# Banded attention by head parity from the first tile on, and the last three subs of the first layer in two wider tiles

## The chip, the cores and the metric

The kernel runs on one core of one Trainium2 chip. The metric is the device time of one execution in microseconds. The kernel before took 940.04 us, the median of 3 runs (939.25 to 941.61).

## The reference, cut to what matters

```python
def _attn_ref(q, k, v):                       # 4 batches, 8 heads, 576 positions, 64 wide
    q_d = q.reshape(B, H, Sd, 4, D).mean(axis=3)      # the same for k and v
    out_up = np.repeat(sm_attn(q_d, k_d, v_d), 4, axis=2)
    mask = np.abs(pos[:, None] - pos[None, :]) < 4    # a band of 7 keys
    scores = np.where(mask, scale * q @ k.T, -1e9)
    out_local = softmax(scores) @ v
    return out_up + out_local
def _moe_ref(x, w_in, w_out, s, b):           # x [2304, 512], w_in [512, 2048], w_out [2048, 512]
    r = np.maximum(x @ w_in, 0.0)
    return (s * (r * r) + b) @ w_out
def _moe2_ref(x, w_in, w_out):
    h = x @ w_in
    return (h - np.tanh(h)) @ w_out
```

The output of the attention, as 2304 tokens of 512, goes through `_moe_ref` and then through `_moe2_ref`.

## The kernel before, in words

**Layers.** Each fp32 operand of the two layers is split into a high part (`wah`, `wbh`, `xh`, `gh`) and a low part (`wal`, `wbl`, `xl`, `gl`), and three products of parts stand for one. Layer one runs over 8 tiles of 288 tokens (`TILES1`, `NS`), layer two over 6 tiles of 384 (`N2`). A tile has 16 turns f. In one, `hidden1` (12 products, L1789) fills one of two banks `hid`, ScalarE makes the rectified and squared value (`activate1`, L1510 to L1516), GpSimd the low part (`g_low`, L994), and `output1` (12 products, L1809), three turns behind (`LAG1`), adds to `acc`. `gh` and `gl` are rings of 4 and 3. At a tile's end `finish1` copies four pieces of `acc` to `ystage` (L1528), and SyncE stores them to `x2T` (L915). Layer two is `hidden2` (L1828), `tanh`, `difference`, `g2_high`, `g2_low` and `output2` (L1846). The first `output2` waits until all of the last `finish1` is done, since it fills the same `acc`.

**Attention.** The pooled attention of each batch, and the dense form of the band for subs 0 and 1 (a sub is 288 tokens; `dense_*` and `late_*`), are many short steps on TensorE, VectorE and ScalarE with two PSUM banks `pa` that are used in turn. For subs 2 to 7 the band is made on VectorE: per sub, four units of (head parity, 5 or 4 tokens a chunk), each a `key_products` (L1166) and a `key_sums` (L1175); then `band_max`, `band_exp`, `band_norm` on 18 rows; then four units of `value_products` (L1238) and `value_sums` (L1246, L1251, L1256). `columns` (TensorE) and `add_up` (VectorE, L1280) bring the result into `xraw`, from which ScalarE makes `x_high` (L1501) and GpSimd `x_low` (L985). In tile 0 the low parts of the weights are made as well: `w1_low`, 32 steps, 17 on GpSimd (L980) and 15 on VectorE (L1116), ahead of the `hidden1` or `output1` of their turn.

**Order.** A planner (`Plan.run`) with assumed costs fixes the order of the steps on each engine before the program is written; on the chip each engine goes through its list in order and waits on semaphores. `lead` is the slack that it leaves to the short attention steps. In the plan of before the buffers `ql`, `kl`, `vl` and `prod` of the band share their place with those of the `late_*` steps, so no band step can start before the last `late_values` (the wait at L1157 to L1160).

Of the kernel before, what the change touches and what calls it, by code (L numbers as in the profile page):

```python
# [13 lines left out]
P = 128  # L14
# [16 lines left out]
UNITS = [(h2, t0, nt) for t0, nt in ((0, 5), (5, 4)) for h2 in range(2)]  # L31
# [74 lines left out]
def turns(tiles, lag):  # L106
# [94 lines left out]
def plan():  # L201
# [84 lines left out]
    for b in range(BATCH):  # L286
# [24 lines left out]
        for i in range(2 * NPAIR):  # L311
# [19 lines left out]
            if b == 0 or qh:  # L331
# [15 lines left out]


    for s in range(SB, SUBS):
        b = s // NSUB  # L350
        for i, (kind, loads, kbytes) in enumerate((("load_queries", 4, 600), ("load_keys", 4, 1000),
                                                   ("load_values", 4, 1000))):
            if s > SB:
# [1527 lines left out]
```

## Time and profile before

| | us |
|---|---|
| median of 3 runs | 940.04 |
| lowest, highest | 939.25, 941.61 |
| the profiled execution | 939.22 |
| its span | 937.4 |
| first `hidden1` product to first `hidden2` product | 46.2 to 531.4 |
| last product ends | 931.4 |
| mean granted TensorE clock | 0.993 |

The profile is one execution. An engine's busy time is the union of its instructions. Matmul ends are modelled, so a matmul's own duration is longer than the time to the next one's start; the chain of waits shows stretches of matmuls with the time that they really took. The profiled execution lies 0.8 us below the median.

### The profile page before, as it was taken

The numbers are of one execution on the slowest core, as the hardware profiler recorded it, in microseconds if no ns is written. First come the engines' busy times: TensorE is split into PE (matmuls) and PEld (weight loads), VectorE is DVE, ScalarE is ACT, GpSimd is POOL, SyncE is SP. The second block draws the span as 40 slices with busy tenths as digits, with TensorE's granted clock in tenths as the row PEclk, the third lists the DMA queues.
The fourth block names the chain that finished last, engine by engine and source line by source line (L and its number), as shares of the span: only waits on it lengthen the run. The fifth ranks groups of instructions, "written<-read, shape, count | busy, mean of one in ns | idle before, by whom it ended". The sixth has DMA issues, their size and how long they took to land.

```text
span 937.4 us, 15481 instructions
## 1 busy us (share of the span) xinstructions
PE 916.3 (98%) x6029; PEld 867.5 (93%) x6029; DVE 519.8 (55%) x680; ACT 412.4 (44%) x966; POOL 292.8 (31%) x288
## 2 busy tenths in 40 slices
PE   8999999999999999999999999999999999999997
PEld 7899889998999899999999999999999999999996
DVE  5758499999999999994002542422323323322321
ACT  2697555445555555536545742322323223222221
POOL 6465553888469954444222100000000000000000
PEclk8999999999999999999999999999999999999999
DMA  8951551443334302202224500200200200100101
GB/s 228 263 215 35 141 158 24 110 125 95 69 97 120 97 20 59 68 1 63 65 71 136 204 1 1 68 1 1 68 1 1 69 1 1 34 1 0 34 1 35
DMA packets 48237, 65.15 MB, mean 70 GB/s; under 512 B 18150, under 2 KB 29988, under 8 KB 48164
## 3 DMA queue, kind: packets, MB, share of 16 engines
q1 hardware_dynamic: 46916, 62.59, 24.0%
q10 hardware_dynamic: 1248, 1.57, 0.6%
q8 instruction: 48, 0.79, 0.4%
q14 instruction: 25, 0.20, 0.1%
HBM read 54.71 MB, written 9.44 MB: 68 GB/s over the span
## 4 chain that ended last, share of the span: by engine, by line
PE 81%; DVE 10%; ACT 4%; issue 3%; SPq 1%; DMA 1%; DVEq 0%; ACTq 0%
PE hid L1828 21%; PE acc L1846 21%; PE acc L1809 17%; PE hid L1789 16%; DVE prod L1238 2%; DVE prod L1246 1%; PE pa L1747 1%; DVE prod L1251 1%; DVE sc L1175 1%; PE pa L1708 1%; DVE oloc L1256 1%; DVE prod L1166 1%; PE pa L1720 1%; DMA first<-in_k_dram 1%; DVE xraw L1280 1%
## 5 line engine op out<-in xcount | busy, mean ns | idle before, releaser
L994 POOL TENSOR_TENSOR gl<-relu,gh 128x288 fp32r<-128x288 f32 x128 | 130.3, 1020 | 194.7 <-PE acc L1809 145.2
L1305 DVE TENSOR_TENSOR gdif<-hid,tanh 128x384 f32<-128x384 f32 x96 | 53.5, 557 | 185.4 <-ACT tanh L1551 185.4
L1809 PE MATMUL acc<-gh,wbh 128*128 128x288 f32 (+1 forms) x512 | 156.0, 305 | 0.0
L1789 PE MATMUL hid<-xh,wah 128*128 128x288 f32 x512 | 155.6, 305 | 0.0
L1809 PE MATMUL acc<-gl,wbh 128*128 128x288 f32 (+1 forms) x512 | 151.5, 296 | 0.0
L1809 PE MATMUL acc<-gh,wbl 128*128 128x288 f32 (+1 forms) x512 | 151.3, 295 | 0.0
L1789 PE MATMUL hid<-xh,wal 128*128 128x288 f32 x512 | 150.7, 296 | 0.0
L1789 PE MATMUL hid<-xl,wah 128*128 128x288 f32 x512 | 147.5, 295 | 1.1 <-POOL xl L985 1.1
L1551 ACT ACTIVATE tanh<-hid 128x384 f32<-128x384 f32 x96 | 47.3, 493 | 189.3 <-PE hid L1828 189.3
L1828 PE MATMUL hid<-x2h,wah 128*128 128x384 f32 x384 | 129.9, 338 | 0.2 <-DVE gdif L1305 0.2
L1828 PE MATMUL hid<-x2l,wah 128*128 128x384 f32 x384 | 129.8, 338 | 0.0
L1828 PE MATMUL hid<-x2h,wal 128*128 128x384 f32 x384 | 129.8, 338 | 0.0
L1510 ACT ACTIVATE relu<-hid 128x288 f32<-128x288 f32 x128 | 52.4, 410 | 141.2 <-PE hid L1789 137.5
L1846 PE MATMUL acc<-wbh,g2h 128*128 128x512 f32 x288 | 112.0, 389 | 0.0
L1846 PE MATMUL acc<-wbl,g2h 128*128 128x512 f32 x288 | 112.0, 389 | 0.0
L1846 PE MATMUL acc<-wbh,g2l 128*128 128x512 f32 x288 | 112.0, 389 | 0.0
L1789 PEld LDWEIGHTS hid<-xh,wah 128*128 128x128 f32 x512 | 96.7, 189 | 1.2 <-issue 0.2
L1809 PEld LDWEIGHTS acc<-gh,wbh 128*128 128x128 f32 x512 | 96.6, 189 | 1.1
L1789 PEld LDWEIGHTS hid<-xh,wal 128*128 128x128 f32 x512 | 96.6, 189 | 0.7
L1809 PEld LDWEIGHTS acc<-gh,wbl 128*128 128x128 f32 x512 | 96.5, 188 | 0.6
L1809 PEld LDWEIGHTS acc<-gl,wbh 128*128 128x128 f32 x512 | 96.5, 188 | 0.0
L1789 PEld LDWEIGHTS hid<-xl,wah 128*128 128x128 f32 x512 | 95.0, 188 | 1.5 <-POOL xl L985 1.5
(148 smaller groups left out, 1576.4 us busy)
## 6 DMA issues: line engine op xcount, KB each, us to landing
wa_raw<-in_moe_w_in_dram SPq DMA_DIRECT2D x8, 1024.0 KB, 7.3
wb_raw<-in_moe_w_out_dram SPq DMA_DIRECT2D x8, 1024.0 KB, 6.0
kl<-in_k_dram SPq DMA_DIRECT2D x23, 240.0 KB
vl<-in_v_dram SPq DMA_DIRECT2D x23, 240.0 KB
x2T<-ystage SPq DMA_DIRECT2D x8, 576.0 KB, 4.2
x2raw<-x2T SPq DMA_DIRECT2D x6, 768.0 KB, 4.5
own<-in_q_dram SPq DMA_DIRECT2D x11, 384.0 KB
own<-in_k_dram SPq DMA_DIRECT2D x9, 384.0 KB
```

Of the source, the lines that this page charges most:

```text
L994: g.tensor_tensor(out=gl[:, turn % LRING1, 0:NS], in0=relu[:, f % 2, :], in1=gh[:, turn % GRING1, 0:NS].bitcast(F32), op=ALU.subtract).the ...
L1166: ve.tensor_tensor(prod[:, 0:nt, :, :], qv, kv, ALU.mult).then_inc(s_mul, 1)
L1175: ve.tensor_reduce(sc0[:, row:row + nt, :], prod[:, 0:nt, :, :], AX_X, ALU.add).then_inc(s_red, 1)
L1238: ve.tensor_tensor(prod[:, 0:nt, :, :], vv, pv, ALU.mult).then_inc(s_mul, 1)
L1246: ve.tensor_tensor(prod[:, 0:nt, 0:3, :], prod[:, 0:nt, 0:3, :], prod[:, 0:nt, 3:6, :], ALU.add).then_inc(s_tree, 1)
L1305: ve.tensor_tensor(gdif[:, f % 2, :], hid[:, f % 2, 0:N2], tanh[:, f % 2, :], ALU.subtract).then_inc(s_dif, 1)
L1510: sc.activation(r, hid[:, f % 2, 0:n], ACT.Relu).then_inc(s_relu, 1)
L1551: sc.activation(tanh[:, f % 2, :], hid[:, f % 2, 0:N2], ACT.Tanh).then_inc(s_tanh, 1)
L1789: one = pe.matmul(dst, w[:, d, cols], x[:, j % XRING, d, :], start=i == 0, stop=i == len(products) - 1)
L1809: one = pe.matmul(acc[:, d, n], w[:, f, cols], g[:, turn % ring, n], start=(f == 0 and p == 0), stop=(f == FT - 1 and p == 2))
L1828: one = pe.matmul(hid[:, f % 2, 0:N2], w[:, d, f * P:(f + 1) * P], x[:, j % 2, d, :], start=(d == 0 and p == 0), stop=(d == KT - 1 and p = ...
L1846: one = pe.matmul(acc[:, i, :], g[:, f % GRING2, i * P:(i + 1) * P], w[:, f, :], start=(f == 0 and p == 0), stop=(f == FT - 1 and p == 2))
```

## The change

It does these things:

- **Tiles.** Layer one has 7 tiles, of 288 (five), 416 and 448 tokens. In the two large ones the output runs two turns behind, and `gh` and `gl` are rings of 2 with wider slots in the same place.
- **ystage** keeps its size, so it holds two of the four pieces of a large tile. `finish1` of a large tile copies two pieces, waits for their store, and copies the other two. `output1` of turn 0 now waits for one piece of the former tile at a time.
- **Band.** Each step is for one head parity: two units, 9 rows, its own loads; `ql`, `kl`, `vl` are half as large. They no longer share a place with the `late_*` buffers, which went to unused parts of the weight and x buffers. `prob` has two slots. The softmax steps run twice as often on half the rows.
- **w1_low** is all on GpSimd.
- **place_up** has two VectorE steps in place of three outside the opening; ScalarE copies the values out of PSUM (two more copies), and frees the bank.
- **rest1.** The four products with `xl` of the first turn of a tile are issued behind an `output1`.
- `lead` for batches 2 and 3 goes from 3 to 2, `load_w1b` of groups 1 and 3 wait for later steps, and the layer-two buffers move.

```diff
-UNITS = [(h2, t0, nt) for t0, nt in ((0, 5), (5, 4)) for h2 in range(2)]
+UNITS = [(t0, min(UNIT, SUB - t0)) for t0 in range(0, SUB, UNIT)]
...
-TILES1 = SUBS
-XRING = 2
+WIDTHS1 = [288, 288, 288, 288, 288, 416, 448]
+STARTS1 = list(itertools.accumulate(WIDTHS1, initial=0))
+TILES1, WIDEST = len(WIDTHS1), max(WIDTHS1)
 LAG1, GRING1, LRING1 = 3, 4, 3
+LARGE, LAG1L, GRING1L, LRING1L = 5, 2, 2, 2
+YSTAGE = KT * NS
...
 def low_maker(f, half):
-    return ("POOL", "DVE")[(f + half) % 2] if turn_of(f, half) >= 3 else "POOL"
+    return "POOL"
...
+def kept(j):
+    return min(KT, YSTAGE // WIDTHS1[j])
...
-    lead = lambda b, late=False: 3 if b > 1 else 1.5 if b else 1.0 if late else 0.0
+    lead = lambda b, late=False: 2 if b > 1 else 1.5 if b else 1.0 if late else 0.0
...
+                if kept(j) < KT:
+                    o.add("ACT", (KT - kept(j)) * act(n), (0,), ("finish1", j, 1), [("store1", j, 0)])
+                    o.add("SP", 0.6, (0, j), ("store1", j, 1), [("finish1", j, 1)], kbytes=n // 2)
...
-                done, before = (s_dup, 3 * n) if in_opening(b, n) else (s_urec, 2 * (count - 1 - NPAIR))
-                ve.wait_ge(s_usum, 2 * count)
-                ve.reciprocal(up[:, hp, cols], up[:, hp, cols]).then_inc(done, 1)
+                if not in_opening(b, n):
+                    r, m = bank("weigh", b, n)
+                    ve.wait_ge(s_free[r], m)
+                    ve.reciprocal(sums, sums).then_inc(s_urec, 1)
+                    ve.wait_ge(s_urec, 2 * (count - 1 - NPAIR) + 1)
+                    ve.tensor_tensor(up[:, hp, cols], up[:, hp, cols], sums, ALU.mult).then_inc(s_urec, 1)
+                    continue
...
             elif kind == "key_products":
-                if s == SB and a == 0:
-                    r, m = bank("late_values", NPAIR - 1)
-                    ve.wait_ge(s_full[r], m)
...
             elif kind == "finish1":
-                j, = key
+                j, part = key
+                lo, hi = ((0, kept(j)), (kept(j), KT))[part]
...
+                if part:
+                    sc.wait_ge(s_stored, 16 * (stores_to(j) - 1))
+                elif j:
+                    sc.wait_ge(s_stored, 16 * stores_to(j - 1))
...
+                if f == 0 and j:
+                    products = products[:2 * KT]
...
+            elif kind == "rest1":
+                j, = key
+                for d in range(KT):
+                    pe.wait_ge(s_xl, KT * (j - 1) + d + 1)
+                    one = pe.matmul(hid[:, 0, 0:WIDTHS1[j]], wah[:, d, 0:P], xl[j][:, d, :], start=False, stop=d == KT - 1)
+                one.then_inc(s_h, 1)
...
-                elif f == 0:
-                    pe.wait_ge(s_y, KT * j)
                 pe.wait_ge(s_gh, turn + 1)
                 for d in range(KT):
                     cols = slice(d * P, (d + 1) * P)
+                    if j and f == 0:
+                        pe.wait_ge(s_y, KT * (j - 1) + d + 1)
```

**GpSimd in tile 0.** Its list from turn 9 on, before (`g_low` of turns 9 to 13). `wal` and `wbl` rows are `w1_low`, `gl` rows are `g_low`, `xl` rows `x_low`, and `own` and `vd` rows are `group_sums` of batch 1.

```order
L994 TENSOR_TENSOR gl<-relu,gh 128x288
L980 TENSOR_TENSOR wbl<-wb_raw,wbh 128x512
L994 TENSOR_TENSOR gl<-relu,gh 128x288 x2
L985 TENSOR_TENSOR xl<-xraw,xh 128x288
L994 TENSOR_TENSOR gl<-relu,gh 128x288 x2
L971 TENSOR_TENSOR own<-own 72x4x64
L974 TENSOR_TENSOR vd<-own 72x2x64
L985 TENSOR_TENSOR xl<-xraw,xh 128x288
```

And after (`g_low` of turns 8 to 12):

```order
L1115 TENSOR_TENSOR gl<-relu,gh 128x288
L1099 TENSOR_TENSOR wbl<-wb_raw,wbh 128x512
L1099 TENSOR_TENSOR wal<-wa_raw,wah 128x4x128
L1115 TENSOR_TENSOR gl<-relu,gh 128x288
L1104 TENSOR_TENSOR xl_58<-xraw_59,xh_60 128x288
L1099 TENSOR_TENSOR wbl<-wb_raw,wbh 128x512
L1099 TENSOR_TENSOR wal<-wa_raw,wah 128x4x128
L1115 TENSOR_TENSOR gl<-relu,gh 128x288
L1104 TENSOR_TENSOR xl_58<-xraw_59,xh_60 128x288
```

Two `w1_low` now stand between two `g_low` up to the last turns of the tile; the `group_sums` of batch 1 moved behind the tile.

**VectorE at the start of tile 0**, before: `cneg` rows are `score_max`, `lkT` is `late_keys`, L1137 and L1142 are `place_up`.

```order
L1148 TENSOR_TENSOR xl<-xraw,xh 128x288 x2
L1116 TENSOR_TENSOR wbl<-wb_raw,wbh 128x512
L1116 TENSOR_TENSOR wal<-wa_raw,wah 128x4x128
L1127 TENSOR_REDUCE cneg<-pa 72x2 x2
L1116 TENSOR_TENSOR wbl<-wb_raw,wbh 128x512
L1116 TENSOR_TENSOR wal<-wa_raw,wah 128x4x128
L1127 TENSOR_REDUCE cneg<-pa 72x2
L1137 RECIPROCAL up<-up 128x72
L1142 TENSOR_TENSOR up<-pa,up 64x72 x2
```

And after, where `sb` rows are `score_max`:

```order
L1272 TENSOR_TENSOR xl_55<-xraw_56,xh_57 128x288 x2
L1287 TENSOR_TENSOR prod<-ql,kl 128x2240
L1246 TENSOR_REDUCE sb<-pa 72x2 x2
L1295 TENSOR_REDUCE sc_95<-prod 128x35
L1246 TENSOR_REDUCE sb<-pa 72x2
L1178 COPY lkT<-pa 128x3x97
L1287 TENSOR_TENSOR prod<-ql,kl 128x1792
L1295 TENSOR_REDUCE sc_95<-prod 128x28
L1325 SCALAR_TENSOR_TENSOR sc_95<-sc_95,mask 128x63
```

The band of sub 2 stands where the low parts of the weights stood. Up to the last `late_add` of tile 0 the list after has six `key_products` (three of 2240 elements, three of 1792), five `key_sums` ahead of the last of these and one behind it, and one `value_products`; the list of before has one `key_products` there.

**ScalarE where layer two begins**, before: the four copies to `ystage` stand ahead of all steps of layer two.

```order
L1534 ACTIVATE wbh<-wb_raw 128x512
L1528 ACTIVATE ystage<-acc,sb 128x288 x4
L1534 ACTIVATE wah<-wa_raw 128x4x128
L1534 ACTIVATE wbh<-wb_raw 128x512
L1551 ACTIVATE tanh<-hid 128x384
```

And after (the first two copies stand five rows ahead of this piece):

```order
L1691 ACTIVATE tanh<-hid 128x384
L1674 ACTIVATE wbh<-wb_raw 128x512
L1674 ACTIVATE wah<-wa_raw 128x4x128
L1699 ACTIVATE g2h<-gdif 128x384
L1674 ACTIVATE wbh<-wb_raw 128x512
L1691 ACTIVATE tanh<-hid 128x384
L1674 ACTIVATE wah<-wa_raw 128x4x128
L1674 ACTIVATE wbh<-wb_raw 128x512
L1674 ACTIVATE wah<-wa_raw 128x4x128
L1668 ACTIVATE ystage_87<-acc,sb 128x448 x2
```

The last two copies stand behind the fourth `tanh` of layer two and three weight copies behind it. On TensorE the first `output2` stands right behind the fourth `hidden2` in both.

## Rows read from the trace of the kernel before

**Rows 1.** Stage table: stretch, length; busy PE, PEld, DVE, ACT, POOL; clock, DMA share, GB/s.

```profile
46.20:120.50 74.30, 70.68 (x596) 66.41 (x594) 47.25 (x85) 55.07 (x136) 43.89 (x44) 0.99 0.45 134
120.50:183.50 63.00, 62.78 (x478) 61.26 (x477) 59.35 (x58) 34.43 (x91) 34.86 (x32) 0.99 0.36 97
183.50:248.20 64.70, 60.51 (x452) 58.17 (x449) 61.80 (x54) 33.62 (x88) 49.68 (x43) 1.00 0.39 96
```

**Rows 2.** Chain of waits: start, time to the next piece, instruction and count.

```profile
480.58 3.20 PE acc L1809 x24
...
555.03 2.12 PE hid L1828 x12
557.15 2.04 PE acc L1846 x9
```

**Rows 3.** TensorE's waits from 46.2 to 531.4 us: total, times, longest.

```profile
PE pa L1761 <- ACT pc L1434: 3.7, 3, 1.8
PE pa L1708 <- DVE xraw L1101: 2.8, 1, 2.8
PE pa L1720 <- DVE xraw L1280: 1.3, 1, 1.3
PE hid L1789 <- POOL xl L985: 1.1, 2, 0.7
```

**Rows 4.** Stage table for the 3.4 us behind the longest of these waits.

```profile
118.40:121.80 3.40, 3.04 (x8) 1.88 (x9) 3.40 (x5) 1.07 (x3) 1.04 (x2) 0.50 0.96 234
```

**Rows 5.** Timeline at that wait: start, duration, instruction.

```profile
114.85 0.45 POOL L974 TENSOR_TENSOR vd<-own 72x128 f32<-72x128 f32 x1
...
115.34 2.99 DVE L1166 TENSOR_TENSOR prod<-ql,kl 128x2240 f32<-128x2240 f32 x1 [3.80 <-PE pa L1654]
116.06 2.58 POOL L974 TENSOR_TENSOR vd<-own 72x128 f32<-72x128 f32 x1
```

**Rows 6.** VectorE's groups by line and shape up to 532 us: busy, mean ns.

```profile
L1238 DVE TENSOR_TENSOR prod<-vl,prob 128x2240 f32<-128x2240 f32 x12 | 32.0, 2670 | 0.6
L1166 DVE TENSOR_TENSOR prod<-ql,kl 128x2240 f32<-128x2240 f32 x12 | 31.5, 2622 | 4.4 <-PE pa L1654 3.8
...
L1166 DVE TENSOR_TENSOR prod<-ql,kl 128x1792 f32<-128x1792 f32 x12 | 25.0, 2087 | 0.3
...
L1116 DVE TENSOR_TENSOR wbl<-wb_raw,wbh 128x512 fp32r<-128x512 f32 x8 | 9.3, 1158 | 2.8 <-ACT wbh L1399 2.7
...
L1116 DVE TENSOR_TENSOR wal<-wa_raw,wah 128x512 fp32r<-128x512 f32 x7 | 5.6, 796 | 2.0 <-ACT wah L1399 2.0
...
L1223 DVE RECIPROCAL rowinv<-rowsum 128x18 f32<-128x18 f32 x6 | 1.6, 266 | 0.2
```

**Rows 7.** GpSimd's groups from 46.2 to 120.5 us: busy, mean ns, idle before.

```profile
L994 POOL TENSOR_TENSOR gl<-relu,gh 128x288 fp32r<-128x288 f32 x16 | 12.9, 806 | 20.4 <-ACT relu L1516 10.2 <-PE acc L1809 10.1
L980 POOL TENSOR_TENSOR wbl<-wb_raw,wbh 128x512 fp32r<-128x512 f32 x8 | 11.2, 1400 | 5.6 <-ACT wbh L1399 5.6
L980 POOL TENSOR_TENSOR wal<-wa_raw,wah 128x512 fp32r<-128x512 f32 x6 | 9.3, 1557 | 0.0
L974 POOL TENSOR_TENSOR vd<-own 72x128 f32<-72x128 f32 x5 | 4.4, 881 | 0.4
L971 POOL TENSOR_TENSOR own<-own 72x256 f32<-72x256 f32 x5 | 3.7, 732 | 2.1 <-DMA own<-in_v_dram 2.1
```

**Rows 8.** Timeline of ScalarE where layer two begins (its first product at 531.39).

```profile
531.59 2.04 ACT L1528 ACTIVATE ystage<-acc,sb 128x288 f32<-128x288 f32 x4 [1.02 <-PE acc L1809]
...
540.61 0.49 ACT L1551 ACTIVATE tanh<-hid 128x384 f32<-128x384 f32 x1
...
541.41 0.62 ACT L1534 ACTIVATE wah<-wa_raw 128x512 fp32r<-128x512 f32 x1
541.93 0.62 ACT L1534 ACTIVATE wbh<-wb_raw 128x512 fp32r<-128x512 f32 x1
```

**Rows 9.** The page's DMA issues: KB each and median us to landing.

```profile
x2T<-ystage SPq DMA_DIRECT2D x8, 576.0 KB, 4.2
```

More of the change, by code:

```diff
@@ L50 @@
 LAG2, GRING2 = 3, 4
+WHERE2 = 2240
 NLOAD = 14
@@ L350, in plan @@
+    last_unit = len(UNITS) - 1
+    for i, (s, h2) in enumerate(halves):
         b = s // NSUB
[L351 to L358 removed]
@@ L359, in plan @@
-        for a, (h2, t0, nt) in enumerate(UNITS):
-            o.add("DVE", add(nt * BAND * HD), (1, s, a), ("key_products", s, a),
-                  [("load_queries", s), ("load_keys", s)] + ([("late_values", NPAIR - 1)] if s == SB else []),
-                  takes="prod")
-            o.add("DVE", dve(nt * BAND * HD), (1, s, a), ("key_sums", s, a),
-                  [("key_products", s, a)] + ([("band_exp", s - 1)] if s > SB and a == 0 else []), gives="prod")
-        o.add("DVE", 0.95, (1, s, 4), ("band_max", s), [("key_sums", s, len(UNITS) - 1)] + (
-            [] if s > SB else [("masks",)]))
@@ new lines, in plan @@
+        for a, (t0, nt) in enumerate(UNITS):
+            o.add("DVE", add(nt * BAND * HD), (1, i, a), ("key_products", s, h2, a),
+                  [("load_queries", s, h2), ("load_keys", s, h2)] + ([("x_low", 0, KT - 1)] if i == 0 else [])
+                  + ([("value_products", *halves[i - 3], last_unit)] if i > 2 else []), takes="prod")
+            o.add("DVE", dve(nt * BAND * HD), (1, i, a), ("key_sums", s, h2, a),
+                  [("key_products", s, h2, a)] + ([("band_exp", *prev)] if prev and a == 0 else []), gives="prod")
@@ L377, in plan @@
+            o.add("DVE", add(3 * nt * HD) + add(2 * nt * HD) + add(nt * HD), (1, i + 1 - h2, 6 + a), ("value_sums", s, h2, a),
+                  [("value_products", s, h2, a)] + ([("late_add", NPAIR - 1)] if s == SB else []), gives="prod")
+        if not h2:
+            continue
         for part, (t0, nt) in enumerate(PARTS[s % NSUB]):
-            after = [("value_sums", s, 1 if t0 + nt <= UNIT else 3), ("place_up", b, weighs(b) - 1),
-                     ("x_low", s - XRING, KT - 1), ("hidden1", s - XRING, FT - 1)]
+            j = tile_of(s, part)
+            after = [("value_sums", s, 1, (t0 + nt - 1) // UNIT), ("place_up", b, weighs(b) - 1),
+                     ("x_low", j - 2, KT - 1), ("hidden1", j - 2, FT - 1)]
@@ L432, in plan @@
         o.add("DVE", KT * dve(N2), (0,), ("x2_split_low", j), [("x2_split_high", j)])
-    for kind, turn in turns(TILES2, LAG2):
+    for kind, turn in turns(TILES2, lambda j: LAG2):
         j, f = divmod(turn, FT)
@@ L449, in plan @@
             if f == 0:
-                after += [("finish2", j - 1, i) for i in range(N2 // P)] if j else [("finish1", last)]
+                after += [("finish2", j - 1, i) for i in range(N2 // P)] if j else [("finish1", last, int(kept(last) < KT))]
             o.add("PE", 9 * mm(DM), (1,), ("output2", j, f), after)
@@ L659, in build @@
     last_unit = len(UNITS) - 1
+    halves = [(s, h2) for s in range(SB, SUBS) for h2 in range(2)]
     def dram(t, offset, pattern):
```

540 lines of the change are left out of this document (315 added, 225 removed).

## The prediction

> **What bounds the kernel now.** I read the stage table first, cut at the first product of each tile. TensorE works in nearly all of it; VectorE has room in tile 0 (47.25 of 74.30 us busy) and none in tiles 1 and 2 (59.35 of 63.00, 61.80 of 64.70) [rows 1], nor, in rows like them, up to tile 5. The chain of waits, second, gives the real step of a product: 24 of 288 columns in 3.20 us, 133.3 ns each; 12 of 384 in 2.12, 176.7; 9 of 512 in 2.04, 226.7 [rows 2]. At 2.4 GHz the columns alone are 120.0, 160.0 and 213.3 ns, so a product costs 13.3, 16.7 and 13.3 ns beside them. Layer two is nothing but such steps; the change can give it nothing but a wait at its start.
>
> So TensorE is the bound, and what is not its own work there is what counts. The list of waits, third: 3.7 + 1.3 + 1.1 + 0.5 (a row not shown) = 6.6 us in tiles 1 to 4, 2.8 us at the end of tile 0, 0.8 us in small pieces [rows 3]. The wait of 2.8 us is for a `late_add` on VectorE, which had a band product of 2.99 us ahead of it [rows 5]; the next 3.4 us went at a granted clock of 0.50, that is 1.2 GHz [rows 4], so 1.7 us of work was lost besides. Together the waits cost about 12 us of the span.
>
> **The change, part by part**, in us of the span of 937.4.
>
> *Wider tiles: -5.0.* Columns times products stay; 8 tiles of 384 products become 7, so 384 products fewer. At 13.3 ns beside the columns that is 384 × 0.0133 = 5.1. If the 768 products of 416 and 448 columns cost 16.7 like those of 384, 768 × 0.0034 = 2.6 of it goes. I take 5.0, since two of the three rows, one on each side of these widths, say 13.3; ends -5.1 and -2.5. The steps of a turn on ScalarE and GpSimd grow with the columns, as TensorE's do; a ring of two is emptied one output before the next-but-one square, and between that and its use lie three TensorE steps of 2.2 us or more, against some 3 us of square and `g_low`.
> TensorE: Matmul & The Clock Gate (the Trainium skill), section Back-to-back issue gap, gives a lone warm product N ÷ 2.4 + 2.5 ns; by that the tiles would be worth an estimated 384 × 2.5 ns = 1.0 us. The trace does not agree: 133.3 ns is 13.3 above 120.0 [rows 2].
>
> *Band steps from tile 0 on: -5.5.* Off VectorE's list go 15 `w1_low`, 9.3 + 5.6 = 14.9 us [rows 6]. The softmax of the band has 36 instructions more, at a price near the 0.27 us of one on 18 elements [rows 6]: +7 to +10. `place_up` loses 16 instructions of some 0.3: -5. Sum about -12. More counts where the work goes: three `key_products` of 2.62 and three of 2.09, 14.1 us [rows 6], with as many sums, now stand in tile 0, in the time that `w1_low` leaves and in the 27 us that VectorE idled. About 25 us of its work leaves the full stretch behind tile 0. The waits of tiles 1 to 4 hang on that stretch: `columns` waits for `score_exp`, which follows a `score_max` queued behind band work, `turn_probs` waits for `add_up`. Ends 0 and -6.6; I take -5.5, near the full one, because the work that leaves is four times the waits. `lead` of 2 for 3 works against it, a reason not to take all. What is late next is TensorE itself.
> `rest1` lets `x_low` be late by one output, 1.6 us, against its longest wait of 0.7 [rows 3]; its 1.1 us are in the 6.6.
>
> *The wait at the end of tile 0: -3.5.* In the new order three `transposes` steps and three layer steps stand between the last `late_values` and the first `scores` of batch 1; before, nothing did. The last `late_add` is behind two `group_sums` and a `band_max`, not behind a product. 2.8 + 1.7 = 4.5 is the most; nothing is the least, as other `late_*` steps have a product of 2.1 to 2.6 us ahead of them now.
>
> *w1_low on GpSimd: +2.* GpSimd was busy 43.9 of 74.3 us in tile 0 [rows 1]. It gets 15 `w1_low` at 1.40 to 1.56 [rows 7], +21 to +23, and loses the `group_sums` there, -4.4 - 3.7 = -8.1 [rows 7]: 57 to 59 of 74.3. But GpSimd steps are held while VectorE multiplies two SBUF operands: one of 0.45 us took 2.58 when it began inside a product of 2.99 [rows 5]. If each of the six products holds it for its full length, 14.1 more, 71 to 73: still under 74.3, without a reserve. The first product of each `hidden1` needs its `w1_low`, so a lag is felt at once. Ends 0 and +10 (below). Here 16 turns of TensorE have 1.5 us of attention steps each beside 3.2 of products, which is the cover. `load_w1b` behind band loads on SyncE: the last group is needed at turn 12 of the output, some 60 us into the tile, and lands in well under ten; nothing.
>
> *finish1 in two parts, tile 5: +0.8.* From the last output of tile 5: two copies at 0.51 × 416/288 = 0.74 [rows 8] make 1.7 with the hand-over, the store 4.2 [rows 9] makes 5.9, one copy 6.7, the second 7.4. `output1` of turn 0 comes after two `hidden1` of 12 × 0.200 = 2.4, at 4.8, and needs the third piece at 6.0 and the fourth 0.6 after it. It waits 0.7 and 0.1. Ends 0 and +2.
>
> *finish1 in two parts, tile 6: +3.9.* The first `output2` needs all four pieces. The last two copies stand behind the fourth `tanh` and three weight copies. That `tanh` cannot begin before the fourth `hidden2` ends, and the first `output2` stands right behind that one. So TensorE waits for: `tanh` 0.40 to the next and a hand-over of 0.1 to 0.3, three weight copies at 0.52 (541.41 to 541.93) [rows 8], two ystage copies at 0.51 × 448/288 = 0.79 [rows 8] = 0.6 + 1.6 + 1.6 = 3.8, and 0.1 to start. The store (4.2) is long done. Before, the four copies stood ahead and nothing waited. Low end 3.2; the high one is 5.6, if the clock falls as after the wait of 2.8 us [rows 4].
>
> *The rest: 0.* Twice as many loads for the band of the same bytes, on a SyncE that has gaps; ScalarE's 32 more copies, on an engine with some 45% free in tiles 1 to 4 [rows 1]. The moved layer-two buffers: no row shows a place that matters.
>
> **Sum:** -5.0 - 5.5 - 3.5 + 2.0 + 0.8 + 3.9 = -7.3; span 930.1. The profiled execution lies 1.8 above its span, 931.9, and the median 0.8 above that: **932.7**.
>
> **Rivals.**
> *VectorE's new room is not where the waits are.* Its steps keep their durations, and each short attention step still finds a band product ahead. For it: the list is full again from the end of tile 0 to some 370 us. Against it: tiles 5 and 6 have no waits at all once the list empties. Then both gains of waiting fall away: -5.0 + 2.0 + 0.8 + 3.9 = +1.7, 941.7. With half of them, 937.2.
>
> *GpSimd becomes the bound in tile 0 (slower).* Place: `w1_low` ahead of each `hidden1`. Price: with two value products and their sums also inside the tile (one of 2.67 [rows 6], the other four fifths of it, and as much again and a little more for the sums, an estimate of 11 us in all), the 57 to 59 become 59 + 14.1 + 11 = 84, 10 us over 74.3. It decides as soon as GpSimd's list is over 74.3 long. The wait at the tile's end then stays too: -5.0 - 5.5 + 0 + 10 + 0.8 + 3.9 = +4.2, 944.2. For it: rows 5. Against it: with products of `w1_low` on VectorE beside it GpSimd still did its `g_low` in 0.81 [rows 7], so holds are not one for one.
> SBUF — State Buffer (the Trainium skill), section Who interferes with whom, says this outright: a VectorE instruction with two SBUF inputs and a GpSimd one that reads SBUF exclude each other for the whole instruction, and who issues first wins. By that rule, which rows 5 bear out with 2.58 for 0.45, the change puts the longest such VectorE work beside the longest GpSimd work, and gives this rival's time.
>
> *All waits go and GpSimd keeps up:* -5.1 - 6.6 - 4.5 + 0 + 0 + 3.5 = -12.7, 927.3.
>
> *The large tiles don't do what they say* (16.7 ns a product, and rings of two that stall): +2.5 and more on the forecast, 935 to 938.
>
> **How the numbers follow.** Forecast 0.44, own range 929 to 936; no gain from waits 0.18 (939 to 943, and 937 for half); GpSimd 0.14 (942 to 947); all goes well 0.14 (926 to 929); large tiles 0.10 (935 to 938). A measurement of this kernel tells about 0.3% or 2.8 us from no change. Faster takes the forecast, the good case, most of the large tiles and a fifth of the first rival: 0.70; within 0.3% most of the first rival: 0.15; slower the second and a rest: 0.15. The range from 926.0 to 942.5 leaves out the slow rival and the tip of the good one.
>
> **What would show it.** The steps of 416 and 448 columns in the chain: 187 and 200 ns. Tile 0 within 74 ± 3 us, GpSimd busy under 70. TensorE's list of waits: no `columns` on `pc` over 1 us; one wait of 3 to 4 us for ystage at the first `output2`. It is wrong if tile 0 is over 80 us, if waits on VectorE in tiles 1 to 4 stay near 6.6, or if layer two takes other than 400 us beside that one wait.

## The result, and the profile after

The changed kernel takes 958.72 us (median of 4 runs, 955.02 to 961.14), the kernel before in the same runs 939.64: a ratio of 1.0197 (95% interval 1.0159 to 1.0234). It is slower by 19 us; 932.7 was forecast, and 958.7 lies far above the range.

The profiled execution took 955.02 us, its span is 953.2, 15.8 above the 937.4 of before. The stage table of the changed kernel, cut at the first product of each tile as in [rows 1] (stretch, length; busy PE, PEld, DVE, ACT, POOL; clock, DMA share, GB/s):

```profile
44.80:131.10 86.30, 74.69 (x594) 70.38 (x592) 75.87 (x92) 55.20 (x141) 61.89 (x47) 0.94 0.40 122
131.10:197.80 66.70, 64.09 (x480) 62.24 (x479) 54.38 (x58) 37.50 (x103) 39.66 (x43) 0.97 0.32 96
197.80:264.95 67.15, 63.33 (x470) 60.23 (x467) 65.27 (x61) 36.56 (x99) 54.23 (x44) 1.00 0.28 81
264.95:328.80 63.85, 60.42 (x438) 59.19 (x437) 59.33 (x57) 33.01 (x86) 50.46 (x44) 0.95 0.34 101
328.80:390.00 61.20, 61.20 (x476) 60.25 (x474) 56.23 (x58) 34.66 (x92) 27.94 (x23) 1.00 0.19 58
390.00:463.80 73.80, 73.80 (x408) 72.97 (x407) 37.68 (x41) 32.40 (x63) 25.42 (x22) 1.00 0.15 47
463.80:546.20 82.40, 82.40 (x409) 76.52 (x408) 19.57 (x25) 43.46 (x79) 19.61 (x17) 1.00 0.30 100
```

Against [rows 1] tile 0 is 86.3 us for 74.3. Tiles 1 to 4 are 258.9 for 249.8 (63.0, 64.7, 57.9, 64.1 before). The last 864 tokens take 156.2 for 161.1. The start is 1.4 earlier, layer two 0.8 longer. In sum: -1.4 + 12.0 + 9.1 - 4.9 + 0.8 = 15.6 of the 15.8.

In tile 0 the clock is 0.94, and VectorE, which was to have room there, is busy for 75.87 of 86.30 us, with 29 us more than before. TensorE's longest waits over the whole span (waiting instruction, releaser; total, times, longest), beside [rows 3]:

```profile
PE pa L1848 <- ACT pc L1554: 5.6, 2, 3.4
PE acc L1997 <- ACT ystage L1668: 3.7, 1, 3.7
PE pa L1780 <- DVE xraw L1220: 3.0, 1, 3.0
PE pa L1887 <- DVE lkT L1178: 2.6, 1, 2.6
PE pa L1887 <- ACT pc L1554: 2.2, 2, 1.1
PE pa L1860 <- DVE lkT L1178: 1.9, 1, 1.9
...
PE hid L1938 <- POOL xl L1104: 1.3, 2, 0.8
```

L1848 is `scores`, L1780 `late_probs`, L1887 `weigh`, L1860 `turn_probs`, L1938 `rest1`, L1997 `output2`. The first `output2` waits as forecast. All others of these rows but `rest1` wait for a short attention step (`score_exp`, `late_add`, `late_keys`), on VectorE or behind one on VectorE. None waits for `w1_low`.

In tiles 0 to 4 the five longest waits, of 2.2 to 3.7 us, are each followed by a stretch at half the clock (a granted clock of 0.50), as in [rows 4]. Two of these stretches (same columns as above):

```profile
75.40:78.60 3.20, 3.20 (x15) 3.20 (x16) 3.13 (x4) 2.29 (x5) 3.20 (x3) 0.50 0.02 5
321.20:327.80 6.60, 5.73 (x22) 5.34 (x23) 6.50 (x10) 3.76 (x11) 4.10 (x7) 0.50 0.38 114
```

The first lies behind a wait of 2.2 us at 73.1, the second behind one of 3.7 at 318.3. In tiles 0 to 4 there are 20.5 us of such stretches, before 3.4.

That makes a simple account, used for every run below. *Waits* are the gaps of over 0.5 us between the starts of two TensorE products, less 0.13 each; *clock* is the loss by the lower clock, half of the time that lies at 0.50 outside of such gaps.

| tiles 0 to 4, us | length | waits | clock | the rest |
|---|---|---|---|---|
| before | 324.1 | 13.1 | 0.4 | 310.6 |
| after | 345.2 | 25.8 | 8.5 | 310.9 |

TensorE's own work is the same; the excess of 21.1 us is 12.7 us of waits, 8.1 us of clock and 0.3 us of the rest.

What a wait comes from shows the chain of waits ahead of the `scores` that waited at 134.4 us, early in tile 1 (start, us, what):

```profile
128.14 3.01 DVE prod L1355
131.15 0.02 issue
131.17 1.45 DVE prod L1363
132.62 0.02 issue
132.65 1.68 DVE prod L1368
...
134.49 1.16 issue
135.64 0.45 DVE sb L1246
...
136.18 0.66 ACT pc L1554 x2
136.84 0.04 issue
136.88 0.75 PE pa L1848
```

The piece of 1.16 us called issue lies inside the third sum, which took 1.38 us from 134.35. A value product with its three sums, 7.5 us, stands ahead of a `score_max` (L1246) of 0.45 us, for which TensorE stands still. In tile 3 the same pattern cost 3.7 us and the 6.6 at half clock.

VectorE's steps themselves are longer than before where GpSimd works beside them. The `group_sums` of batch 1 in tile 0, by line and shape (count, busy, mean ns), first of the kernel before, then of the changed one:

```profile
L1186 DVE TENSOR_TENSOR own<-own 128x384 f32<-128x384 f32 x6 | 3.3, 554 | 2.0 <-PE pa L1747 1.5 <-DMA own<-in_q_dram 0.3 <-DMA own<-in_k_dram 0.2
```

```profile
L1305 DVE TENSOR_TENSOR own<-own 128x384 f32<-128x384 f32 x6 | 7.4, 1228 | 0.0
```

### The profile page after: what moved, and what is told of

Same layout as the page of the kernel before. It is cut to its first block, busy times and chain, and to the rows that moved or that the text cites. A ratio compares the mean times of both kernels' runs of the same rounds, so it can differ in the third digit from the quotient of the medians.

```text
span 953.2 us, 14786 instructions
## 1 busy us (share of the span) xinstructions
PE 918.1 (96%) x5645; PEld 861.2 (90%) x5645; DVE 525.7 (55%) x685; ACT 410.7 (43%) x948; POOL 306.9 (32%) x283
## 4 chain that ended last, share of the span: by engine, by line
PE 74%; DVE 14%; SPq 5%; issue 3%; ACT 2%; DMA 1%; DVEq 0%; ACTq 0%
PE hid L1979 21%; PE acc L1997 21%; PE acc L1960 15%; PE hid L1930 14%; DVE prod L1355 2%; DVE sc L1295 2%; DVE prod L1368 2%; DVE prod L1363 2%; DVE prod L1287 2%; SPq L964 1%; SPq L788 1%; PE pa L1887 1%; DMA wb_raw<-in_moe_w_out_dram 1%; DVE xraw L1400 1%; PE pa L1848 1%
## 5 line engine op out<-in xcount | busy, mean ns | idle before, releaser
L1425 DVE TENSOR_TENSOR gdif<-hid,tanh 128x384 f32<-128x384 f32 x96 | 53.5, 557 | 189.5 <-ACT tanh L1691 189.4
L1930 PE MATMUL hid<-xh,wah 128*128 128x288 f32 (+2 forms) x448 | 148.2, 332 | 0.0
L1930 PE MATMUL hid<-xh,wal 128*128 128x288 f32 (+2 forms) x448 | 142.6, 319 | 0.0
L1930 PE MATMUL hid<-xl,wah 128*128 128x288 f32 (+2 forms) x424 | 134.8, 319 | 0.0
L1115 POOL TENSOR_TENSOR gl<-relu,gh 128x288 fp32r<-128x288 f32 x80 | 89.2, 1118 | 103.6 <-PE acc L1960 82.6
L1997 PE MATMUL acc<-wbh,g2h 128*128 128x512 f32 x288 | 112.3, 390 | 3.7 <-ACT ystage L1668 3.7
L1997 PE MATMUL acc<-wbl,g2h 128*128 128x512 f32 x288 | 112.6, 391 | 0.0
L1997 PE MATMUL acc<-wbh,g2l 128*128 128x512 f32 x288 | 112.4, 390 | 0.0
L1960 PE MATMUL acc<-gh,wbh 128*128 128x288 f32 (+1 forms) x320 | 99.2, 310 | 0.0
L1646 ACT ACTIVATE relu<-hid 128x288 f32<-128x288 f32 (+2 forms) x112 | 49.6, 443 | 114.1 <-PE hid L1930 77.2
L1960 PE MATMUL acc<-gl,wbh 128*128 128x288 f32 (+1 forms) x320 | 94.9, 296 | 0.0
L1960 PE MATMUL acc<-gh,wbl 128*128 128x288 f32 (+1 forms) x320 | 94.8, 296 | 0.0
L1434 DVE TENSOR_TENSOR g2l<-gdif,g2h 128x384 fp32r<-128x384 f32 x96 | 53.6, 558 | 63.6 <-ACT g2h L1699 62.4
L1699 ACT ACTIVATE g2h<-gdif 128x384 fp32r<-128x384 f32 x96 | 50.4, 525 | 68.7 <-DVE gdif L1425 68.7
L1979 PEld LDWEIGHTS hid<-x2h,wah 128*128 128x128 f32 x384 | 72.1, 188 | 3.4
```

What stands on the lines that cost most here:

```text
L1115: g.tensor_tensor(out=low, in0=relu[:, f % 2, 0:n], in1=high.bitcast(F32), op=ALU.subtract).then_inc(s_gl, 1)
L1425: ve.tensor_tensor(gdif[:, f % 2, :], hid[:, f % 2, 0:N2], tanh[:, f % 2, :], ALU.subtract).then_inc(s_dif, 1)
L1434: ve.tensor_tensor(g2l[:, f % GRING2, :], gdif[:, f % 2, :], g2h[:, f % GRING2, :].bitcast(F32), ALU.subtract).then_inc(s_g2l, 1)
L1646: sc.activation(r, hid[:, f % 2, 0:n], ACT.Relu).then_inc(s_relu, 1)
L1699: sc.activation(g2h[:, f % GRING2, :], gdif[:, f % 2, :], ACT.Copy).then_inc(s_g2h, 1)
L1930: one = pe.matmul(dst, w[:, d, cols], x[j][:, d, :], start=i == 0, stop=i == 3 * KT - 1)
```

## The experiments

The theories: **A**, VectorE's list in tile 0 is over-full with band steps, and its short steps come late; **B**, GpSimd's `w1_low` is what bounds tile 0; **C**, SyncE's later loads are. What the runs gave, with the same account (the tiles' columns in us, tiles 0 to 4; one profiled execution each):

| run | median | tile 0 | tiles 1 to 4 | waits | clock |
|---|---|---|---|---|---|
| before | 939.6 | 74.3 | 249.8 | 13.1 | 0.4 |
| after | 958.7 | 86.3 | 258.9 | 25.8 | 8.5 |
| e1 short w1_low | 952.2 | 81.2 | 255.7 | 20.0 | 4.7 |
| e2 short products | 953.1 | 82.6 | 259.3 | 21.6 | 9.0 |
| e3 equal tiles | 956.4 | 91.4 | 254.4 | 25.0 | 8.3 |
| e5 = e3, band late | 946.2 | 77.6 | 256.6 | 17.3 | 3.0 |
| e7 = e3, w1_low shared | 958.5 | 80.7 | 263.5 | 24.5 | 8.3 |
| e6 = e3, both | 941.7 | 70.5 | 257.7 | 13.1 | 3.4 |
| e8 = after, durations, own room for y | 944.7 | 76.6 | 258.2 | 19.4 | 2.2 |
| e9 = e6, lead 3 | 938.1 | 72.3 | 256.3 | 12.5 | 3.4 |
| e10 = e6, no split | 944.7 | 74.3 | 261.5 | 20.3 | 3.3 |
| e11 = e6, durations | 933.8 | 68.9 | 248.5 | 6.8 | 3.1 |
| e12 = e11, band early | 945.4 | 72.4 | 262.5 | 18.8 | 3.9 |

The medians of before in these runs lie from 939.6 to 941.0. Up to tile 1 the lists of e3 are those of the changed kernel, step for step, and its tile 0 took 5 us more in its profiled execution, so a single tile's length tells 5 us and not 1 when the waits are many; medians decide there, and the tile 0 of e1 and e2 by itself tells little.

By the ratios to the kernel before, the whole can be added up: e6 +0.14%, `w1_low` to GpSimd (e5) +0.47%, the band from tile 0 on (e3) +1.05%, the wide tiles (the change) +0.31%, in sum the 1.97% of the result.

### e1_short_low: w1_low without operands

```
+ if (f + half) % 2 and turn_of(f, half) >= 3:
+     g.memset(lo.bitcast(F32), 0.0).then_inc(s_w1low, 1)
+     continue
```

> The changed kernel with the 15 w1_low that the change gave to GpSimd written as zeros there (no operand is read; that part of the weights' low halves is left out). Every list keeps its order. Theory A (VectorE's list is too long in tile 0: it was busy 75.9 of 86.3 us, and its steps with two SBUF operands were stretched by GpSimd's, own sums 1.23 us for 0.55): own sums back to some 0.6, ks to 0.5, dprob of line 1212 to 0.6, in sum 8 to 10 us off VectorE's list, tile 0 from 86.3 to 76 to 79, the median down by 7 to 10 to about 950. Theory B (GpSimd's list is the bound, w1_low comes late): all 12 us go, tile 0 74, median 946 or less. Theory C (SyncE's later and more numerous loads make the waits): tile 0 stays at 84 or more.

952.21 us, ratio 1.0119 (1.0096 to 1.0142). The 15 steps fell to 0.53 us each. `own` fell from 1228 to 867 ns, not to 600, and tile 0 to 81.2, not to 76. Theory B falls: with half of the `w1_low` work gone 7 us of tile 0's excess stay, and GpSimd had idled for 24 us in the changed kernel's tile 0 already. 6.5 us of the median hang on these 15 steps being short and reading nothing; which of the two counts, the run does not say.

Theory C falls by the changed kernel's own trace: in tile 0 VectorE waits 8.2 us in all, for ScalarE and for TensorE, and TensorE 11.7 us, and none of it ends with a load.

### e2_short_band: five key products cut to 64 elements

```
+ if (s, h2, a) in ((2, 0, 1), (2, 1, 0), (2, 1, 1), (3, 0, 0), (3, 0, 1)):
+     ve.tensor_tensor(prod[:, 0, 0, :], ql[:, 0, :], kl[:, 0, :], ALU.mult)
...
```

> The changed kernel with five key products of tile 0 cut from 2240 or 1792 elements to 64 (the scores of those steps are then wrong; that part of the product is left out), the sums and all else in place. Five times 2.8 us, 14 us, leave VectorE's list in tile 0. Theory A: that is more than the tile is too long, tile 0 falls to 74 to 77 and has at most one wait over 2 us; GpSimd's steps get shorter too. Theory B: the products held GpSimd, so tile 0 falls as well, but no more than in the run with short w1_low. Theory C: 84 or more. Tiles 1 to 3, whose products are whole, keep their 3.7, 2.5 and 5.9 us over the kernel before by any theory, unless tile 0 hands its lateness on; then tile 1 is 63 to 64.

953.13 us (ratio 1.0106 to 1.0158). A had said 74 to 77 for tile 0; it is 82.6. Only some 10 of the 14 us left VectorE's list (it was busy for 69.4 of the 82.6 us), and for a reason that the timeline shows. GpSimd and VectorE around the third short product, then the last one (start, duration, instruction):

```profile
75.31 1.54 POOL L1099 TENSOR_TENSOR wbl<-wb_raw,wbh 128x512 fp32r<-128x512 f32 x1
```

```profile
75.63 1.30 DVE L1288 TENSOR_TENSOR prod<-ql,kl 128x64 f32<-128x64 f32 x1
...
98.37 0.22 DVE L1288 TENSOR_TENSOR prod<-ql,kl 128x64 f32<-128x64 f32 x1
```

Alone, 64 elements take 0.22 us. Begun inside a `w1_low`, they take 1.30 and end at 76.93, 0.08 behind its end at 76.85. Three of the five went this way (1.30 to 1.32), two did not (0.19, 0.22). So the hold that [rows 5] showed on a GpSimd step falls on VectorE as well, for the whole rest of the other's step. This is what SBUF — State Buffer (the Trainium skill), section Who interferes with whom, says: who issues first has the pair, and the other fully blocks; the trace agrees, with 1.30 for 0.22 us.

TensorE's waits in tiles 0 to 4 fell only from 25.8 to 21.6 us. The key sums of 2.2 us and the value products were still in the list, so this alone does not settle whether the amount of work or the place of the short steps in it is the cause; e8 and e12 bear on that.

### e3_equal and e4_where: the wide tiles, and the place of layer two's buffers

```
-WIDTHS1 = [288, 288, 288, 288, 288, 416, 448]
+WIDTHS1 = [288] * 8
```

> The changed kernel with eight tiles of 288 columns in place of five of 288, one of 416 and one of 448; buffers keep their places. By the trace of the changed kernel the wider tiles gave 4.9 us in tiles 5 and 6 and cost the wait of 3.7 us for ystage at the first output2: with equal tiles the one is lost and the other goes, so the median stays within 2 us of 958.7 (957 to 961). If the wider tiles did nothing for the steps (the rival), it is 955. Tiles 0 to 3 keep their waits.

956.42 us (ratio 1.0147 to 1.0185), within the forecast. The last 864 tokens take 158.9 us in three tiles and 156.2 in two: the wider tiles give 2.7 us, where -5.0 was taken. The chain of the changed kernel has them as

```profile
427.68 2.27 PE hid L1930 x12
...
502.57 2.43 PE hid L1930 x12
```

189 and 203 ns a product, some 16 above the 173.3 and 186.7 of the columns at 2.4 GHz. In the profiled executions two wide tiles with the wait for ystage cost 1.0 us more than three equal ones, in the medians 2.3.

```
-    at[0] = o_att
+    at[0] = o_att + (2240 - o_att) % 16384
```

> The kernel before with one edit: the layer-two buffers begin at the place that the change gives them (6.0 KB further on). The median of hidden2's step fell from 176.5 to 173.0 ns in the changed kernel. If the place is the cause, layer two falls from 400.0 to 396.4 us, hidden2's median step is 173, and the median falls by 3.5 to 936.1. If the cause is elsewhere (g2h and g2l, or the ring of weights), 939.6 as before.

The kernel before with this edit takes 937.93 us, ratio 0.9968 (0.9956 to 0.998). The place is the cause. Twelve `hidden2` products in the chain, before [rows 2] 2.12 us, now:

```profile
702.28 2.08 PE hid L1828 x12
```

Summed, `hidden2` gives back 3.7 us and `output2` takes 1.1 more (its median step stays at 227 ns, but a third of them went to 229 to 233), so layer two takes 397.4 us, a microsecond more than expected. So the 16.7 ns beside the columns of 384 were not all a price of that width: the buffers' place made 3.4 of them.

### e5, e6, e7: band late or early, w1_low shared or not

```
 o.add("DVE", ..., ("key_products", s, h2, a), [...]
-      + ([("x_low", 0, KT - 1)] if i == 0 else [])
+      + ([("late_values", NPAIR - 1)] if i == 0 else [])      # e5, e6
 def low_maker(f, half):
-    return "POOL"
+    return ("POOL", "DVE")[(f + half) % 2] if turn_of(f, half) >= 3 else "POOL"      # e6, e7
```

> The changed kernel with eight tiles of 288 (as in e3_equal, which is its pair) and the first key product held behind the last late_values as in the kernel before: no band step lies in tile 0 but the first. Theory A (band steps in tile 0 are what makes its waits; the 12 steps with their sums and the softmax are some 40 us of VectorE's list): tile 0 falls from e3's 91.4 to 75 to 77, though all w1_low stay on GpSimd, and the median from 956.4 to 941 to 945. Theory B (w1_low on GpSimd holds VectorE): tile 0 is 80 or more, since all 29 stay there. The later band gives tiles 1 to 4 the full list again: waits there 7 to 10 us.

> As e5_late_band, and the 15 w1_low back on VectorE as before. What is then left of the change is the band of one parity at a time, columns and loads in that order, products with low x behind an output, the place of the layer-two buffers, a lead of 2. Theory A: 1 us from e5 either way, 938 to 944. Theory B: tile 0 comes down to 74 only here. Both: layer two 396.5 to 397.5 without a wait.

> As e3_equal (band from tile 0 on), with the 15 w1_low back on VectorE. VectorE's list in tile 0 gets 15 steps of 0.8 to 1.2 us more and GpSimd's 15 of 1.4 to 1.6 less. Theory A: tile 0 stays at 85 to 92, no better than e3's 91.4 by more than 5. Theory B: it falls to 76 or less.

Medians 946.19 (ratio 1.0044 to 1.0078), 941.73 (1.0002 to 1.0026) and 958.53 (1.0157 to 1.0214). The band alone is worth 10.2 us of the median (e3 to e5), or 16.8 where `w1_low` is shared (e7 to e6). Sharing `w1_low` is worth 4.5 with a late band and nothing clear with an early one (e7 lies 2.1 above e3): in e7 tile 0 came out at 80.7, between what A (85 or more) and B (76) had said, and tiles 1 to 4 gave 9.1 back. e5 came out 1 us above A's range, and tile 0 below B's 80. So the band in tile 0 is the larger part, GpSimd's steps beside VectorE's are a second one, and neither theory alone has the numbers. What e6 shows besides: with band and `w1_low` as before, tile 0 takes 70.5 us, less than before's 74.3, but tiles 1 to 4 take 7.9 more, with the band of one parity at a time, the lead of 2 and the split product.

### e8_costs: nearer durations in the planner, and room for ystage

```
-  o.add("DVE", add(384) + add(192), (0, b, n), ("group_sums", b, n), after)
+  o.add("DVE", 2.4 if b else add(384) + add(192), (0, b, n), ("group_sums", b, n), after)
-  o.add("POOL", pool(384) + pool(192) if n < 6 else 1.5, ...
+  o.add("POOL", pool(384) + pool(192) if n < 6 else 2.1 if b else 1.5, ...
-  o.add("DVE", 0.65 if opening else 0.6 if b else 0.4, ..., ("place_up", b, w), ...
+  o.add("DVE", 0.65 if opening else 1.5 if b else 0.85, ..., ("place_up", b, w), ...
-  o.add("DVE", add(3 * nt * HD) + add(2 * nt * HD) + add(nt * HD), ..., ("value_sums", ...
+  o.add("DVE", 1.1 * (add(3 * nt * HD) + add(2 * nt * HD) + add(nt * HD)), ..., ("value_sums", ...
-  [("store1", j, 0)])
+  [("store1", j, 0) if j < TILES1 - 1 else ("finish1", j, 0)])
```

> The changed kernel with the planner's durations nearer to those of its trace (group_sums of batch 1 on VectorE 2.4 for 1.26, on GpSimd 2.1 for 1.5, place_up 1.5 for 0.6 and 0.85 for 0.4, value_sums a tenth more), and, in another place of the program, the last two pieces of tile 6's output copied to a room of their own, so that they need no store before them. If the order was bad because the planner took the short steps of VectorE for shorter than they are, tiles 0 and 1 lose half of their excess (tile 0 78 to 82, tile 1 63 to 65) and the median falls by 6 to 10 beside the next. If no order can help because the list is simply too long, tile 0 stays within 3 us of 86.3. The first output2 waits 0 to 1 us for 3.9, 3.5 off the median in either case.

944.69 us, ratio 1.0043 (1.0028 to 1.0058): 14.0 us off. Between the profiled executions layer two is 3.9 shorter, without the wait at its first `output2`, and tile 0 is 9.7 shorter. No instruction of tile 0 was changed for that, only its place in a list. But the planner also took two of six key products out of tile 0 (its list had 6 and 2 value products, now 4 and 2), so better order and fewer band steps come together here. Tiles 1 to 4 gained 0.7, less than expected, and tile 5 lost 2.4.

A new wait is long, `rest1` for `x_low`:

```profile
PE hid L1945 <- POOL xl L1108: 4.3, 4, 2.1
```

Its timeline, GpSimd and then VectorE:

```profile
183.57 3.39 POOL L1094 TENSOR_TENSOR own<-own 128x384 f32<-128x384 f32 x1
187.04 1.40 POOL L1097 TENSOR_TENSOR ks<-own 128x192 f32<-128x192 f32 x1
188.40 1.40 POOL L1119 TENSOR_TENSOR gl<-relu,gh 128x288 fp32r<-128x288 f32 x1
189.76 6.24 POOL L1108 TENSOR_TENSOR xl<-xraw,xh 128x288 fp32r<-128x288 f32 x4
```

```profile
183.62 2.48 DVE L1359 TENSOR_TENSOR prod<-vl,prob 128x2240 f32<-128x2240 f32 x1
...
190.18 2.51 DVE L1359 TENSOR_TENSOR prod<-vl,prob 128x1792 f32<-128x1792 f32 x1
```

`x_high` had been ready at 188.7. The four `x_low` took 6.2 us beside value products and their sums, all of two SBUF operands, where 3.2 is what four took in tile 0 of before; the output of 1.6 us ahead of `rest1` is too short a cover for that.

### e9, e10, e11, e12: what is left in tiles 1 to 4

```
-    lead = lambda b, late=False: 2 if b > 1 else 1.5 if b else 1.0 if late else 0.0
+    lead = lambda b, late=False: 3 if b > 1 else 1.5 if b else 1.0 if late else 0.0
```

> e6_late_shared with the planner's lead of 3 us for the attention of batches 2 and 3 again, as before the change. Tiles 1 to 4 took 257.7 us in e6 and 249.8 in the kernel before, though nearly all that is left of the change there is the band of one parity at a time, the split product and this lead. If the lead of 2 is what lets TensorE run into columns and pc, tiles 2 to 4 come down by 4 to 6 us of their 192.0, and the median from 941.7 to 936 to 938. If not, 940 to 943.

938.07 us, ratio 0.9975 (0.9964 to 0.9985), 3.7 below e6 and at the edge of what was forecast: by the medians of ten runs each the lead of 2 is a cost. But the profiled executions don't place it: tiles 2 to 4 are 189.4 for 192.0, tiles 0 and 1 are 3.0 longer, and the start is 2.1 earlier.

For e10 the planner adds `rest1` directly behind its `hidden1`:

```
             chain = ("hidden1", j, f)
+            if split:
+                rested.add(j)
+                o.add("PE", 4 * mm(n), (1,), ("rest1", j), [chain, ("x_low", j, KT - 1)])
+                chain = ("rest1", j)
```

> e6_late_shared with the four products of low x right behind the eight others of a tile's first hidden1, and no output between them. e6 waited 3.6 us in three pieces for x_low behind the output at the start of tile 2. If the output covers what it can, the waits for x_low grow by up to 1.6 us at each of six tiles, by 2 to 6 us in all, and the median is 944 to 947. If the split itself is a cost (the waits come from x_low being late on GpSimd whatever stands ahead), 940 to 942.

944.68 us (ratio 1.0026 to 1.0056), 3.0 above e6 and within the forecast: the order with the split product is the better one. But not for the reason that was given. `rest1` is in none of the waits now, where it had 2.6 us in e6; the waits that grew are those of `transposes` for `add_up`, 0.4 us in e6, while those of `columns` for it fell from 4.7 to 2.1:

```profile
PE pa L1736 <- DVE xraw L1404: 6.2, 4, 2.9
```

e11 is e6 with the durations of e8.

> e6_late_shared with the planner's durations of e8_costs. In e8 they took 10 us out of tile 0, in which the list was over-full. Here tile 0 has only 2.6 us of waits. If the durations help wherever short steps of VectorE are between band steps, tiles 1 to 4 fall from 257.7 to 250 to 253 and the median to 934 to 937, the fastest so far. If they helped in e8 only because they moved band products out of tile 0, the median stays at 940 to 944.

933.81 us (932.91 to 936.11), ratio 0.9926 (0.9907 to 0.9945): faster than the kernel before by 7 us, and than every other run here. Tiles 1 to 4 fell from 257.7 to 248.5, and TensorE's waits in tiles 0 to 4 from 13.1 to 6.8. Its longest are

```profile
PE hid L1938 <- POOL xl L1104: 3.2, 3, 2.6
...
PE pa L1732 <- DVE xraw L1400: 1.1, 2, 0.7
```

so the wait for `x_low` at tile 2 is half of what stays. Here the planner moved no band step out of tile 0: there was only one. It did move two value products into tile 5, which took 3.2 us more (55.3 for 52.1). The kernel before was not run with these durations, so how much of the 7 us is the change's and how much the durations' stays open; the moved buffers are about 3 of them (e4).

e12 is e11 with the band from tile 0 on.

> e11_six_costs with one line other: band steps from tile 0 on, as in the change. It is also e7_early_shared with the corrected durations. Tiles 0 to 4 took 344.2 us in e7 and 317.4 in e11. If starting the band early is bad by itself on this chip (its products lie beside w1_low and hold and are held), they take 332 to 340 here and the median is 950 or more. If the wrong durations did all of the harm, they take 317 to 322 and the median is 932 to 936. In between, both count, each with its share.

945.38 us (ratio 1.0036 to 1.007). Tiles 0 to 4 take 334.9 us, 17.5 more than in e11 and 9.3 less than in e7. The bound of the expectation was 950 for the median, and it is 945; the tiles came in the range of "bad by itself". So both count, the early band for 11.6 us of the median, the durations for 13.1 (e7 to e12).

Where the early band costs is another place than in the changed kernel. Tile 0 takes 72.4 us, less than the 74.3 of before, though VectorE is busy for 67.9 of them; beside e11 it is 3.5 longer. The other 14.0 of the 17.5 us lie in tiles 1 to 4 (72.0 for 64.2 in tile 1 alone). So with nearer durations a nearly full list in tile 0 did not make it long.

## Why the prediction was wrong

**The account of the cause was right in kind and used at the wrong place.** The forecast took waits and the clock behind them as what the change could give. In tiles 0 to 4 the result is nearly all those two: +12.7 and +8.1 us. Of the prediction's own signs, the steps of the wide tiles (189 and 203 ns for 187 and 200), GpSimd under 70 us and the wait at the first `output2` came; tile 0, which it said would be wrong over 80 us, took 86.3.

**Band steps from tile 0 on: -5.5 was taken; with the rest of the change in place it is +10 to +17** (e5 to e3, e11 to e12, e6 to e7). This is the step that failed. It counted VectorE's work (15 `w1_low` away, 27 idle us) as if a full list were the harm and a less full one the cure. The band work put into tile 0 did leave the later stretch, but tiles 1 to 4 got shorter by 2.2 us at best for it (254.4 in e3, 256.6 in e5) and longer in the other pairs (263.5 in e7 against 257.7 in e6, 262.5 in e12 against 248.5 in e11). What the runs showed in its place: tile 0 has the densest row of short attention steps (594 TensorE instructions for the 438 to 480 of tiles 1 to 4, with the same 384 of the layers in each), and where one of them came to stand behind a band step of 2 to 3 us, or behind a product and its sums of 7.5, TensorE could stand still. The 27 of 74 us for which VectorE idled there were slack for those steps under the order that the planner made. That is not the whole of it, since with nearer durations tile 0 was full and short, and the early band was paid for in tiles 1 to 4 (e12); why there, no run shows. The first rival (the room is not where the waits are) said rightly that nothing is gained in the later tiles, and missed tile 0.

**VectorE's list: -12 was taken.** Its busy time in layer one rose by 8 us, from 360.6 (all eight tiles) to 368.3 (the seven lines above). Summed by step, `w1_low` left with 14.8 us and the softmax of the band took 9.0 more, as said. `place_up` gave back 3.2 and not 5, since its reciprocal on twice as many elements takes 1.05 us for 0.60. Then come steps that got longer beside GpSimd's, a hold that the prediction had for GpSimd's steps and nowhere for VectorE's: the `group_sums` of batch 1 by 6.0 (554 to 1228 ns for six `own` is 4.0 of them), the 24 `key_products` by 4.9, `late_norm` by 2.3. Five `w2_low` more in the stretch, 5.2 us, are work that came forward from layer two.

**w1_low on GpSimd: +2 was taken; -2.1 (e7 against e3) to +4.5 (e5 against e6) measured.** The size was in the range, its reason was not. GpSimd was busy for 61.9 us, under the 70 that were said, and no product waited for it. Its price is what it does to VectorE (e1), and that depends on what else VectorE has there. So the slow rival, GpSimd the bound of tile 0, gave the right sign by the wrong mechanism.

**The wait at the end of tile 0: -3.5 was taken.** The old wait went. In its place stand 3.0 us for another `late_add`, at 115.9, 2.5 at the first `scores` of batch 1, and two stretches at half clock. VectorE's timeline ahead of that `late_add` (L1220):

```profile
111.65 1.16 DVE L1305 TENSOR_TENSOR own<-own 128x384 f32<-128x384 f32 x1
112.85 1.32 DVE L1308 TENSOR_TENSOR ks<-own 128x192 f32<-128x192 f32 x1
114.09 2.00 DVE L1295 TENSOR_REDUCE sc<-prod 128x28 f32<-128x1792 f32 x1
116.23 2.49 DVE L1355 TENSOR_TENSOR prod<-vl,prob 128x2240 f32<-128x2240 f32 x1
118.64 0.45 DVE L1220 TENSOR_TENSOR xraw<-pa,up 128x288 f32<-128x288 f32 x1
```

Ahead of 0.45 us lie 7.0 us of a `group_sums` at more than twice its length alone, key sums and a value product. The prediction looked at the last of the four `late_add`, which is indeed behind no product, and not at the third.

**Wider tiles: -5.0 was taken, -2.7 measured (e3).** A term of the right sign, mis-sized. The row of 384 columns at 16.7 ns was put aside as one of three; 416 and 448 cost like it. The low end, -2.5, was right. For 384 the buffers' place decided 3.4 ns; no run moved those of the wide tiles.

**finish1, tile 6: +3.9 was taken, 3.7 to 3.9 measured** (e8 removes it). In the changed kernel's profiled execution no stretch at 0.50 came behind this wait. In e1 and e2, which have it too, 3.4 and 6.8 us of one did, and layer two took 402.4 and 403.2 us for 400.8; the 5.6 of the prediction's high end was no idle bound. **finish1, tile 5: +0.8 was taken, nothing measured**: no gap there.

**"The rest: 0"** held a gain of 3 us, the moved buffers of layer two (e4). No row of before could have sized it, but 384 columns costing 3.3 ns more than 288 and 512 was a sign that something else than the width was in it.

**A cost that was nowhere: the planner's durations.** The prediction read the order as given. The planner's own times have tiles 0 to 4 at 306.8 us before the change and at 306.0 behind it; the chip took 324.1 and 345.2. The planner took a `group_sums` of batch 1 for 1.26 us where up to 2.9 was the case beside `w1_low` (1.63 + 1.31), and a `place_up` for 0.6 where the trace of the changed kernel has 1.05 + 0.42. They had little to spoil before, and 10 us in the full tile 0. With them mended, and without the early band and the wide tiles, the kernel is 7 us faster than before (e11); which part gives it is shown for the moved buffers alone.

**The parts are tied.** The wider tiles need 1.4 subs of the band by the start of tile 5. With the band begun late, the planner's own times put 13 to 14 us of waiting into tile 4 for them; that version was not run. So they need an early band, which costs more than the 2.7 us that they give.

**What stays open.** What decides whether a stretch at 0.50 follows a wait: 1.5 to 2.5 us of waiting brought one in some places and none in others. The opening, too, ended anywhere from 43.9 to 48.2 us, with 0 to 10.2 us of it at 0.50, though the steps there are the same in e1, e2 and the changed kernel, which have 46.4, 43.9 and 44.8. So the spans of two single executions tell less than the medians. Where e9's 3.7 us lie, and why the split product pays. Why the early band costs 14 us in tiles 1 to 4 of e12. And why 416 and 448 columns cost 16 ns beside the columns.

## What to carry to other kernels

Idle time of an engine that many short steps pass through can be their slack and not room. Before long steps are moved there, look who waits for the short ones, and move them only where nobody does. Where the order comes from assumed durations, compare these with the trace first, with the neighbours that the steps will have after the change: mending four of them was worth 8 to 13 us here, nearly as much as the late band (10 to 17).

## What the runs showed of the hardware

- A VectorE product of 64 elements from two SBUF operands took 0.22 us alone and 1.30 inside a GpSimd step of 1.54, and ended 0.08 us behind it; the `own` sums went from 0.55 to as much as 1.63.
- Moving the buffers of layer two by 6.0 KB took 3.4 ns off a 384-wide product (twelve in 2.12 and in 2.08 us, nothing else changed), and added 2 to 6 ns to a third of the 512-wide ones.
- 416 and 448 columns cost 189 and 203 ns a product, 16 ns beside the columns, where 288 and 512 cost 13.3.
- In the changed kernel stretches at a granted clock of 0.50, 3.4 or 6.8 us long, came behind waits of 2.2 to 3.7 us of TensorE. Five waits brought 20.5 us of them in tiles 0 to 4 and took 8.5 us beside the 25.8 of the waits.
